# One VectorE pass per head for masks and maxima, a shared copy of the turned probabilities, and other orders of work at three places of an attention and experts kernel

## The diff under test

In place of one masking pass per half and one pass for all maxima, VectorE makes one pass per head, which adds the mask, scales by the negated factor and leaves the minimum beside it; the mask is scaled to match, and the exponential is taken with scale -1. The copy of the turned probabilities is divided, four heads to ScalarE and four to VectorE. The means are summed from eight windows, with the remaining rows of the values in the 32 rows that were empty; the first loads, the first exponentials and the first sums come in another order, and the keys of the second batch are loaded and reduced in halves. In the last three tiles the values are multiplied ahead of the gate parts, and the first preferences and hits of routing are issued within the last two tiles. In the slot chain TensorE is given small matmuls whose result nobody reads.

```diff
@@ -54,6 +54,8 @@
 R_STEPS, R_MORE = 48, 1
 FB = 22
 UNITS = 7
+HACT = 4
+NSUM = 8
 HD = DM // 2
 HALVED = 24
 EARLY = 20
@@ -261,14 +263,20 @@
         @block.sync
         def _(sp):
             def load_k(b):
-                if b > 0:
+                if b > 1:
                     for hv in range(2):
                         sp.wait_ge(kwin_moved[hv], b)
                     sp.wait_ge(s["kmax_ready"], 2 * b)
                     sp.dma_start(k_s[:, :, :], kT[b]).then_inc(k_in[0], 16)
                 else:
                     for hv in range(2):
-                        sp.dma_start(k_s[:, 2 * hv:2 * hv + 2, :], kT[b, :, 2 * hv:2 * hv + 2, :]).then_inc(k_in[hv], 16)
+                        load_half_k(b, hv)
+
+            def load_half_k(b, hv):
+                if b > 0:
+                    sp.wait_ge(kwin_moved[hv], b)
+                    sp.wait_ge(s["kmax_ready"], 2 * b - 1 + hv)
+                sp.dma_start(k_s[:, 2 * hv:2 * hv + 2, :], kT[b, :, 2 * hv:2 * hv + 2, :]).then_inc(k_in[hv], 16)
 
             def load_q(b, part):
                 if b > 1:
@@ -286,11 +294,16 @@
 
             load_k(0)
             load_q(0, 0)
-            for i in range(3):
+            def load_first_v(i):
                 sp.dma_start(vwin[0][:, 4 * i:4 * i + 4, :], vw[0, :, 4 * i:4 * i + 4, :]).then_inc(vf_in[i], 16)
+
+            for i in range(2):
+                load_first_v(i)
+            load_half_k(1, 0)
+            load_q(0, 1)
             sp.dma_start(wgate[:, :, :], w_gate).then_inc(s["wgate_in"], 16)
-            load_q(0, 1)
-            load_k(1)
+            load_half_k(1, 1)
+            load_first_v(2)
             for part in range(2):
                 load_q(1, part)
             for part in range(2):
@@ -391,13 +404,13 @@
             c(g.memset(mask[:, :, :], 0.0))
             for wh in range(2):
                 m = mask[64 * wh:64 * wh + 64, :, 0:LP]
-                c(g.affine_select(out=m, in_=m, compare_op=ALU.is_ge, fill=-1.0e9, base=-1,
+                c(g.affine_select(out=m, in_=m, compare_op=ALU.is_ge, fill=-1.0e9 * float(np.sqrt(D)), base=-1,
                                   pattern=[[0, 3], [1, LP]], channel_multiplier=-1))
-                c(g.affine_select(out=m, in_=m, compare_op=ALU.is_ge, fill=-1.0e9, base=2 * WINDOW - 1,
...
@@ -435,11 +450,14 @@
                 c(g.affine_select(out=sel32[:, :], in_=sel32[:, :], compare_op=ALU.not_equal, fill=1.0,
                                   base=-32 * gi, pattern=[[-1, SLOTS]], channel_multiplier=1))
             c(g.memset(avgw[:, :, :], 1.0 / BLOCK))
-            aw = avgw[:, :, :]
-            for sign, base, pat in ((1, -PAD, [[64, NW], [-32, 32]]), (-1, PAD + 31, [[-64, NW], [32, 32]]),
-                                    (1, -PAD, [[0, NW], [0, 32]]), (-1, PAD + QW - 1, [[0, NW], [0, 32]])):
+            aw = avgw[0:LP, :, :]
+            for sign, base, pat in ((1, -PAD, [[64, NSUM], [-32, 32]]), (-1, PAD + 31, [[-64, NSUM], [32, 32]]),
+                                    (1, -PAD, [[0, NSUM], [0, 32]]), (-1, PAD + QW - 1, [[0, NSUM], [0, 32]])):
                 c(g.affine_select(out=aw, in_=aw, compare_op=ALU.is_ge, fill=0.0, base=base, pattern=pat,
                                   channel_multiplier=sign))
+            aw = avgw[LP:P, :, :]
+            c(g.affine_select(out=aw, in_=aw, compare_op=ALU.is_equal, fill=0.0, base=-2 * NSUM,
+                              pattern=[[-1, NSUM], [1, 32]], channel_multiplier=0))
             made["avgw"] = step[0]
             means(0)
             windows(1)
@@ -595,16 +617,16 @@
                     t = nc.tensor.transpose(ps[:, 7, c * P:(c + 1) * P], xo[n % XB][:, c * P:(c + 1) * P], ident[:, :])
                 t.then_inc(s["x_turned"], 1)
 
-            def sum_windows(b, bank, w0=0, w1=NW):
+            def sum_windows(b, bank, w0=0, w1=NSUM):
                 if b == 0:
                     pe.wait_ge(vf_in[w0 // 4], 16)
                 else:
                     for part in (va_in, vw_in):
                         pe.wait_ge(part[b % 2], 16 * ((b + 1) // 2))
                 for w in range(w0, w1):
-                    i = mm(ps[32 * (w % 4):32 * (w % 4) + 32, bank, :], lhsT=avgw[0:LP, w, :], rhs=vwin[b % 2][0:LP, w, :],
-                           start=w < 4, stop=w >= NW - 4)
-                if w1 == NW:
+                    i = mm(ps[32 * (w % 4):32 * (w % 4) + 32, bank, :], lhsT=avgw[:, w, :], rhs=vwin[b % 2][:, w, :],
+                           start=w < 4, stop=w >= NSUM - 4)
+                if w1 == NSUM:
                     i.then_inc(s["parts_done"], 1)
 
             def join_windows(b, bank):
@@ -631,9 +653,8 @@
             pe.wait_ge(s["const_step"], made["avgw"])
             sum_windows(0, 7, 0, 4)
             sum_windows(0, 7, 4, 8)
+            join_windows(0, 7)
             score(2)
-            sum_windows(0, 7, 8, NW)
-            join_windows(0, 7)
             for n in range(NN):
                 turn(n)
                 if n == 1:
@@ -642,11 +663,16 @@
                     flip(n - 1)
                 if n + 3 < NN:
                     score(n + 3)
-                if n > 0:
+                if n > NN - 4:
+                    weigh(n)
                     gate_parts(n - 1)
-                weigh(n)
-                if n > 0:
                     gate_sum(n - 1)
+                else:
+                    if n > 0:
+                        gate_parts(n - 1)
+                    weigh(n)
+                    if n > 0:
+                        gate_sum(n - 1)
                 if n % NT in (2, 4) and n // NT < B - 1:
                     pe.wait_ge(s["masked"], 2 * (n + 2) + 2)
                     if n % NT == 2:
@@ -849,8 +875,15 @@
             experts(E - 3, False, True, True, False)
             experts(E - 2, False, False, True, False)
             experts(E - 1, False, False, False, False, True)
+            def busy(n):
+
+                for _ in range(n):
+                    mm(ps[:, 7, 0:P], lhsT=tri16[:, :], rhs=ones16[:, :], start=True, stop=True)
+
             last_turn(TB - 1)
+            busy(5)
             last_score(TB - 1)
+            busy(3)
 
 
             sem_pe = s["s_pe"]
...
             pe.wait_ge(s["l_kept"], 1)
             nc.tensor.transpose(ps[:, 0, R], lT[R, :], ident[R, R]).then_inc(s["l_turned"], 1)
+            busy(4)
             pe.wait_ge(s["s_step"], 1)
...
@@ -966,11 +1004,13 @@
 
             def exps(n, heads):
                 if 0 in heads:
-                    act.wait_ge(s["maxed"], n + 1)
+                    act.wait_ge(s["masked"], 2 * n + 1)
                     if n >= 4:
                         act.wait_ge(s["normed"], n - 3)
                 for i in heads:
-                    e = a.activation(sc[n % 3][:, i, :], sc[n % 3][:, i, :], ACT.Exp, bias=nmax[n % 3][:, i:i + 1],
+                    if i == HP:
+                        act.wait_ge(s["masked"], 2 * n + 2)
+                    e = a.activation(sc[n % 3][:, i, :], sc[n % 3][:, i, :], ACT.Exp, bias=nmax[n % 3][:, i:i + 1], scale=-1.0,
                                      accum_out=den[n % 4][:, i:i + 1])
                 if H - 1 in heads:
                     e.then_inc(s["exped"], 1)
@@ -979,7 +1019,7 @@
                 act.wait_ge(s["transposed"], n + 1)
                 if n > 1:
                     act.wait_ge(s["pv_done"], n - 1)
-                a.copy(pT[n % 2][0:KC, :, :], ps[0:KC, 4:6, :].rearrange("p a (b c) -> p (a b) c", c=P)
+                a.copy(pT[n % 2][0:KC, 0:HACT, :], view(ps, 4 * 512, [[P, HACT], [1, P]], 0, KC)
                        ).then_inc(s["pT_ready"], 1)
 
             def keep_parts(n):
@@ -1001,9 +1041,8 @@
                 a.copy(vpart[:, :], ps[:, bank, :]).then_inc(s["parts_kept"], 1)
 
             spread()
-            exps(0, range(H // 2))
+            exps(0, range(H))
             keep_windows(0, 7)
-            exps(0, range(H // 2, H))
             exps(1, range(H))
             for n in range(NN):
                 if n > 1:
@@ -1158,15 +1195,13 @@
                 dve.wait_ge(s["scored"], n + 1)
                 if n >= 3:
                     dve.wait_ge(s["transposed"], n - 2)
-                for r in range(2):
-                    w.scalar_tensor_tensor(view(sc[n % 3], r * (HP * KC), [[KC, HP], [1, KC]]),
-                                           view(ps, (s_bank(n) + r) * 512, [[KC, HP], [1, KC]]),
-                                           1.0 / float(np.sqrt(D)), view(mask, kind * KC, [[0, HP], [1, KC]]),
-                                           ALU.mult, ALU.add).then_inc(s["masked"], 1)
-
-            def tops_of(n):
-                dve.wait_ge(s["masked"], n * 2 + 2)
-                w.tensor_reduce(nmax[n % 3][:, :], sc[n % 3][:, :, :], X, ALU.max, negate=True).then_inc(s["maxed"], 1)
+                for i in range(H):
+                    m = w.tensor_tensor_reduce(sc[n % 3][:, i, :],
```

(60 more changed lines are left out.)

## The computation

```python
def _attn_ref(q, k, v):                       # 4 batches, 8 heads, 768 rows, 64 columns
    block, window = (32, 16)
    k_sum = k.reshape(B, H, nb, block, D).max(axis=3)
    v_sum = v.reshape(B, H, nb, block, D).mean(axis=3)
    scores_l = scale * np.matmul(q, k.transpose(0, 1, 3, 2))
    mask_l = np.abs(pos[:, None] - pos[None, :]) < window
    scores_s = scale * np.einsum('bhsd,bhnd->bhsn', q, k_sum) + np.log(block)
    scores_l_m = np.where(mask_l, scores_l, -1000000000.0)
    scores_all = np.concatenate([scores_l_m, scores_s], axis=-1)
    a = np.exp(scores_all - np.max(scores_all, axis=-1, keepdims=True))
    a = a / (np.sum(a, axis=-1, keepdims=True) + 1e-09)
    return np.matmul(a, np.concatenate([v, v_sum], axis=2))

def _moe_ref(x, w_gate, w1, w2):              # 3072 rows of 512, 8 experts of 384 rows each
    # rows go to experts by descending logit until an expert is full
    out[mask] = np.maximum(x[mask] @ w1[e], 0.0) @ w2[e]

def _moe2_ref(x, phi, w1, w2):                # 32 slots, 4 for each of 8 experts
    logits = x @ phi
    d = softmax of logits over the rows;  slot_input = d.T @ x
    slot_out[e] = np.maximum(slot_input[e] @ w1[e], 0.0) @ w2[e]
    return (softmax of logits over the slots) @ slot_out
```

## Where the time went without the edit

| | us |
|---|---|
| median of 3 executions | 672.42 |
| lowest, highest | 668.77, 674.51 |
| the profiled execution | 673.16 |
| its span in the trace | 671.4 |
| TensorE busy (share of the span) | 592.9 (88%) |
| VectorE busy | 316.6 (47%) |
| ScalarE busy | 203.3 (30%) |
| GpSimd busy | 116.8 (17%) |

### One profiled run, no edit

How to read it: one execution, slowest core, us unless ns; L and a number is a source line. 1 busy time by engine, 2 the same in 40 slices (tenths; PEclk the granted TensorE clock), 3 DMA queues, 4 the chain that set the end, 5 groups by cost and what they waited for, 6 DMA issues and landing times.

```text
span 671.4 us, 12535 instructions
## 1 busy us (share of the span) xinstructions
PE 592.9 (88%) x4757; PEld 337.0 (50%) x4757; DVE 316.6 (47%) x813; ACT 203.3 (30%) x683; POOL 116.8 (17%) x156
## 2 busy tenths in 40 slices
PE   3789999972159999999999999999999999997994
PEld 2557676761135445445446446445545546543363
DVE  4678898957753632643552463363450130002322
ACT  3769787860011012112113103103203203111122
POOL 5506360301010012021020120220210210202000
PEclk9989999995559999999999999999999999998998
DMA  8946572118750334325226133053044046216998
GB/s 354 419 155 253 228 297 83 49 65 332 309 172 1 126 124 177 126 62 235 102 72 250 34 141 125 3 170 127 3 149 149 3 173 250 64 64 254 360 366 300
DMA packets 22012, 112.95 MB, mean 168 GB/s; under 512 B 2576, under 2 KB 9360, under 8 KB 15312
## 3 DMA queue, kind: packets, MB, share of 16 engines
q1 hardware_dynamic: 15744, 98.96, 38.0%
q0 software_dynamic: 2768, 7.08, 3.8%
q10 hardware_dynamic: 3456, 6.29, 2.4%
HBM read 99.35 MB, written 12.98 MB: 167 GB/s over the span
## 4 chain that ended last, share of the span: by engine, by line
PE 76%; DVE 13%; issue 3%; ACT 3%; DMA 2%; POOL 1%; DVEq 0%; ACTq 0%; SPq 0%; POOLq 0%
PE ps L784 27%; PE ps L816 23%; DVE hit L1328 3%; PE ps L558 2%; PE ps L605 2%; PE ps L585 2%; PE ps L919 2%; ACT sc L973 2%; PE ps L718 2%; PE ps L568 2%; PE ps L674 1%; PE ps L595 1%; DVE sc L1162 1%; PE ps L725 1%; PE ps L680 1%
## 5 line engine op out<-in xcount | busy, mean ns | idle before, releaser
L784 PE MATMUL ps<-xT,w1s 128*128 128x384 f32 x512 | 190.9, 506 | 0.0
L816 PE MATMUL ps<-w2s,hT 128*128 128x512 f32 x384 | 174.7, 600 | 0.0
L784 PEld LDWEIGHTS ps<-xT,w1s 128*128 128x128 f32 x512 | 90.1, 191 | 46.8 <-issue 4.5
L816 PEld LDWEIGHTS ps<-w2s,hT 128*128 128x128 f32 x384 | 69.7, 190 | 71.5 <-issue 69.3
L1032 ACT ACTIVATE hT<-ps 128x384 f32<-128x384 f32 x92 | 43.6, 490 | 156.0 <-PE ps L784 143.8
L973 ACT ACTIVATE sc<-sc,nmax 128x120 f32<-128x120 f32 x192 | 73.5, 389 | 6.8 <-DVE nmax L1169 6.8
L495 POOL DMA_INDIRECT xg<-x_rows,idx x24 | 28.9, 1202 | 200.8 <-DVE idx L1296 166.1
L1032 ACT ACTIVATE yb<-ps 128x512 f32<-128x512 f32 x24 | 14.3, 597 | 122.4 <-PE ps L816 122.4
L1328 DVE TENSOR_TENSOR hit<-rm,piv 128x768 bf16<-128x768 f32 (+1 forms) x35 | 39.1, 1118 | 1.2
L1032 ACT ACTIVATE xT<-ps 128x384 f32<-128x384 f32 x32 | 14.1, 489 | 83.2 <-PE ps L718 82.9
L973 ACT ACTIVATION_READ_ACCUMULATOR sc<-sc,nmax 128x1 f32 x192 | 37.1, 193 | 0.0
(11 more groups left out here) (240 smaller groups left out, 692.3 us busy)
## 6 DMA issues: line engine op xcount, KB each, us to landing
w1s<-w SPq DMA_DIRECT2D x8, 2048.0 KB, 7.3
w2s<-w SPq DMA_DIRECT2D x8, 2048.0 KB, 7.4
units<-v SPq DMA_DIRECT2D x7, 2048.0 KB, 11.6
units<-v SPq DMA_DIRECT2D x10, 1024.0 KB, 9.9
vwin<-vw SPq DMA_DIRECT2D x6, 1024.0 KB, 10.8
vwin<-vw SPq DMA_DIRECT2D x3, 2048.0 KB, 12.5
x_rows<-xo ACTq DMA_DIRECT2D x24, 256.0 KB, 3.3
k_s<-kT SPq DMA_DIRECT2D x3, 1600.0 KB, 7.9
```

What stands on the lines that cost most here:

```text
L784: i = mm(ps[:, 2 + fc % 2, 0:CAP], lhsT=w1s[:, c, fc * P:(fc + 1) * P], rhs=xT[:, c, :], start=c == 0, stop=c == DC - 1)
L816: i = mm(ps[:, 4 + j, :], lhsT=hT[:, fc, j * P:(j + 1) * P], rhs=w2s[:, fc, :], start=fc == 0, stop=fc == FC - 1)
```

## A guess before measuring

The prediction took one VectorE loop to set attention's pace and summed 672.4 - 4.5 (tiles) - 4 (opening) - 3 (end of attention) - 0.5 (slot chain) = 660.4, say 661 us, range 652 to 671.

## Timing with the edit

Run time went up by 1.3%.

The change made the kernel slower: 680.19 us median (678.7 to 681.82) against 672.12 us of the kernel before on the same chip, a ratio of 1.0128 with a 95% interval of 1.0093 to 1.0164. The profiled execution took 681.46 us, its span 679.7 us.

A forecast was written before the change was run, and what follows sets the result against it.

The forecast's parts named there:

- One VectorE loop sets the pace: Attention stage: after a tile is normalised, TensorE turns it and scores a later one, which VectorE masks before normalising the next.
- VectorE gains about 0.25 us a tile: Attention tiles: eight passes, 1.5 us, replace about 2.45 us of maxima and masks; four turned heads add about 687 ns.
- ScalarE's halved copy: Attention tiles: ScalarE's copy of turned heads, 0.91 us in the chain, is halved; with VectorE's gain, 4 to 5 us.
- 4 us in the opening: Opening: eight window sums instead of twelve, placed earlier, and all eight heads at once save an estimated 4 us.
- 3 us at the end of attention: End of attention: preferences and a 1.50 us hit pass move under waits of earlier tiles, for 3 us.
- 0.5 us in the slot chain: Slot chain: small matmuls may prevent TensorE's 0.50 clock, but the load of the slot logits then decides; 0.5 us counted.
- The other side: Attention loop: passes with minimum cost 0.35 us, loop 1 us longer per tile, 681 us; slower by over 1%, chance 0.11.

## Afterwards

### Why the prediction was wrong

**Main cause.** The copy of four turned heads, moved to VectorE behind its copy of the output rows, met the new order of the last steps. In the last three tiles the product with the values had been moved ahead of the gate parts, so that only TensorE's turn of the output rows stood in front of it, and TensorE stood idle for 1.58 us in each while VectorE made its two copies. Its granted clock was then 0.50, the 1.2 GHz level, from 144.4 to 154.6 us, and the product within this time took 1.98 in place of 1.15 us. From the sums of the fourth batch to the first hits it took 46.7 us against 39.9 before: 6.8 of the 8.3 us between the two profiled executions. Each of three single edits takes the loss away from the 680.19 us: with ScalarE copying all eight heads again 671.94 us (that stretch 39.7 us), with VectorE's copy put ahead of its other copy 671.04 us (40.2 us), with the old order of the last steps 674.01 us (41.8 us). In these three the clock was at 1.00 until 149.3, 153.7 and 152.0 us. In the second of them VectorE does the same work as in the change, so that its load alone is not the cause.

**The copy by itself.** Put into the kernel before with nothing else, the copy cost as much, in another place: 681.09 us behind the other copy and 682.74 us ahead of it, against 672 us. There the twelve middle tiles took 72.2 and 69.8 us in place of 64.0. With the copy behind, 6.2 of the 8.2 us are TensorE's own matmuls, which took longer at a mean granted clock of 0.91. In no kernel tried did the copy on VectorE win anything clear of noise: it adds 0.68 us a tile to VectorE and takes 0.42 us (1.01 to 0.59) from ScalarE, which had not set the pace.

**"One VectorE loop sets the pace" and "VectorE gains about 0.25 us a tile", 4 to 5 us over the tiles.** This is the step that failed. The single durations were nearly right: a pass took 0.204 us from start to start against the estimate of 0.17 to 0.20, and the copy 0.681 us against 0.687. But I added up VectorE's work and took the sum for the length of the loop, and VectorE for what attention waits for. In twelve tiles of the kernel before, TensorE was busy for 59.29 of 64.00 us at a granted clock of 1.00, and from 49 to 118 us it waited for VectorE for 3.9 us in all. From these an estimate: nothing taken from VectorE could win more than some 4 us in that stretch of 13 tiles, about 0.3 us a tile. With the change these waits rose to 7.4 us, 2.3 of them for the copy. The maxima's 1.14 us had lain beside TensorE's turn of the output rows; the eight passes, 1.63 us, stand behind the score, where 1.22 us of masking had stood. With the per-head passes alone VectorE was busy 4.5 us less in twelve tiles (57.09 to 52.56), and yet that stretch was not shorter, and the kernel gained only 2 us, against some 16 by the sum (0.8 us times 20). The copy was then counted as paid from time that had lain beside the loop.

**ScalarE's halved copy.** It did fall, from 1.01 us to 0.59 us, but ScalarE had slack: with the copy split alone, VectorE's part behind its other copy, its busy time in twelve tiles fell by 4.3 us and the stretch grew by 8.2 us.

**"4 us in the opening".** The first product with the values did start at 21.55 instead of 27.15 us. But the sums of the second batch wait for values that land at 36.4 us: TensorE stood idle for 2.31 us there, and its clock was at 0.50 from 35.1 to 42.0 us. The lead was 2.9 us when that batch was joined. And even that is not the change's: with the old opening and only the masks changed, that mark came at 47.90 us, before the 50.26 us of the new opening. I had taken the kernel before from one execution in which the first sixteen sums took 3.64 us; in another they took 1.92 us.

**"3 us at the end of attention".** Nothing came of it even without VectorE's copy: from the fourth batch's join to the first hits it took 39.7 us, against 39.9 before. From the last gate sum to the first hits it was 1.5 us less (2.5 in place of 4.0), since the preferences had lain beside the last tile's gate chain and only the hit pass behind it; and as much was lost ahead of it, where the join to the last gate sum took 37.2 in place of 35.9 us. The hit pass of 1.5 us now stands in front of the last normalisation. With VectorE's copy it became a loss: the product, moved ahead of the gate parts, waited 1.58 us for that copy in each of the last three tiles, and the clock was at 0.50 from 144.4 to 154.6 us. Restoring the old last steps brought 674.01 us, and moving the copy ahead 671.04 us: each breaks this pair.

**"0.5 us in the slot chain".** The small matmuls moved the fall of the clock and did not prevent it: TensorE stood at 0.50 from 617.0 to 620.4 us before and from 642.7 to 646.1 us after. The chain goes through the load of the slot logits, as the prediction said. The first fall had lain ahead of this load, where the chain does not go through TensorE; the second lies behind it, on the chain. Ahead of the second, TensorE, done sooner with its earlier work, stood idle for 2.20 us where it had stood 0.29 us before. The pieces of the chain before and after (start us, us, what):

```profile
623.13 7.27 DMA lg<-slot_logits
...
635.91 0.87 PE ps L907 x6
636.78 9.68 PE ps L919 x176
```

```profile
629.67 7.42 DMA lg<-slot_logits
...
642.59 1.47 PE ps L945 x6
644.06 10.72 PE ps L957 x176
```

Counted from the first hits, the logits landed 0.9 us sooner, and TensorE's two pieces behind them took 12.2 us in place of 10.6. So the rest from the first hits to the end took 515.0 us against 514.3. These are one execution each; in the profiled executions of the six trial kernels that rest was 513.6 to 515.4 us.

**The other side.** The way to the slower side that I named gave 681 us, right in the number by luck and wrong in the reason: I put it on passes of 0.35 us, and they took 0.204. By its own terms (672.4 + 20 - 4 - 3 - 0.5) it would also have come to 685 us. The copy I held for paid was the cost.

**What stays open.** Where the copy costs depends on the kernel around it: in the twelve middle tiles when it is alone, mostly in the last tiles within the change. Why TensorE's clock falls at one batch change and not at the next was not isolated: with the copy ahead in the change the middle took 70.1 us in its one profiled execution, with granted clocks of 0.83 and 0.85 in two stretches of 20 us, and with the copy behind and the old last steps it took 66.7 us without a fall. Nor was the kernel before seen in a profile with a fast opening, so how its twelve tiles go after one is not known, and with it how much of the longer middle of the per-head passes is the loop.

### What to carry to other kernels

Before work is moved between engines, draw the loop of one step and mark which of an engine's operations stand on it: an operation that leaves from beside the loop pays for nothing that is put on it, and the engine's busy sum hides that. Add up first how long the busiest engine waits for the one that is to be relieved: by that estimate there is no more to win. A move that makes TensorE wait can cost more than the wait, since here the clock was at 0.50 after such waits and TensorE's own work slowed. Compare stages of a profile with those of several executions before counting a late start as something to be saved.

### What the runs showed of the hardware that was not expected

An addition of two SBUF tiles of 8 columns on VectorE took 0.16 us in most tiles, and 1.78 us while GpSimd copied keys within SBUF. The kernel after (timeline: start us, us, engine, line):

```profile
91.20 4.28 POOL L440 COPY kwin<-k_s 128x2304 f32<-128x2304 f32 x2
93.72 1.78 DVE L1208 TENSOR_TENSOR den<-den,eps 128x8 f32<-128x8 f32 x1
...
101.11 0.16 DVE L1208 TENSOR_TENSOR den<-den,eps 128x8 f32<-128x8 f32 x1
```

The addition ended at 95.50 us, when GpSimd's two copies ended at 95.48 us. The eight masking passes just before it, with one operand in PSUM, kept their pace. The Trainium skill, "SBUF — State Buffer", section "SBUF: two separate sides", says that VectorE operations with two SBUF inputs and GpSimd operations that read SBUF share a pair of ports that one of them holds for a whole instruction; the trace agrees, with these 1.78 us. With the per-head passes alone these additions took 6.3 us in all (twelve from 50 to 118 us), against 4.6 us (thirteen) in the kernel before, which may be some of why the cheaper masks gained so little; no run shows it.

The start of TensorE's clock differs from execution to execution, and the view of stretches hides it. In the kernel before the first clock record of the trace stands at 19.6 us; ahead of it the view shows 1.00, while sixteen sums at 14.60 us took 3.64 us. With the per-head passes alone the first record stands at 14.2 us, and the same sums took 1.92 us; with the copy alone behind it stands at 25.4 us, and they took 3.64 us. So the time ahead of the first record is read from the matmuls' own durations, which here are those of the lower level.
